# Gated linear attention in blocks of 64 tokens: scores inside groups of four tokens by element products instead of TensorE levels, for three of four batches

**Profile.** The page is one execution under the profiler, slowest core; times in us unless marked ns, Lnnn a source line. Parts: engine busy times, 40 slices in busy tenths (PEclk is TensorE's granted clock), DMA queues, the critical chain, the costliest instruction groups (busy, mean ns, idle before and its releaser), DMA issues.

```text
span 704.4 us, 22554 instructions
## 1 busy us (share of the span) xinstructions
PE 681.0 (97%) x10084; PEld 643.7 (91%) x10084; DVE 435.8 (62%) x747; ACT 252.4 (36%) x516; POOL 262.4 (37%) x242
## 2 busy tenths in 40 slices
PE   3888999999999999999999999999999999999998
PEld 2886899999999999999999899999999999999997
DVE  6986666763987654463787764365498651222875
ACT  2245534342445412122246432212245441121553
POOL 6563565561632342251253324142353220030432
PEclk9999999999999999999999999999999999999999
DMA  8432634322001300202102111101000100000000
GB/s 200 109 90 54 156 116 132 104 58 69 2 2 58 81 22 24 69 3 69 26 1 58 47 58 24 47 25 25 25 1 2 36 35 1 1 0 1 1 35 34
DMA packets 22991, 33.46 MB, mean 48 GB/s; under 512 B 3856, under 2 KB 15888, under 8 KB 22896
## 3 DMA queue, kind: packets, MB, share of 16 engines
q1 hardware_dynamic: 21680, 30.07, 15.9%
q10 hardware_dynamic: 1216, 1.97, 1.1%
HBM read 27.31 MB, written 4.72 MB: 45 GB/s over the span
## 4 chain that ended last, share of the span: by engine, by line
PE 93%; issue 3%; POOL 2%; DVE 1%; DMA 1%; ACT 1%; ACTq 0%; POOLq 0%
PE acc L839 8%; PE att L690 7%; PE acc L840 7%; PE acc L844 7%; PE hb L820 7%; PE hb L821 7%; PE hb L822 7%; PE acc L879 5%; PE hb L859 5%; PE hb L861 5%; PE acc L887 5%; PE hb L860 5%; PE acc L880 5%; PE att L737 3%; PE hb L690 1%
## 5 line engine op out<-in xcount | busy, mean ns | idle before, releaser
L1316 DVE SCALAR_TENSOR_TENSOR r_lo<-hb,r_hi 128x386 fp32r<-128x386 f32 (+1 forms) x96 | 53.5, 557 | 177.3 <-ACT r_hi L1034 177.2
L1034 ACT ACTIVATE r_hi<-hb 128x386 fp32r<-128x386 f32 (+1 forms) x96 | 47.2, 492 | 242.6 <-PE hb L822 242.6
L1415 POOL TENSOR_TENSOR k_t<-k_t,blocks 112x512 f32<-112x512 f32 x60 | 82.5, 1377 | 137.9 <-PE att L690 128.7
L1454 POOL TENSOR_TENSOR r_lo<-conv,r_hi 128x384 fp32r<-128x384 f32 x64 | 63.5, 992 | 141.4 <-ACT r_hi L1049 141.4
L839 PE MATMUL acc<-r_hi,w_ch_hi 128*128 128x386 f32 (+1 forms) x288 | 103.1, 358 | 0.0
L820 PE MATMUL hb<-u_hi,w_ch_hi 128*128 128x386 f32 (+1 forms) x288 | 97.7, 339 | 0.0
L821 PE MATMUL hb<-u_hi,w_ch_lo 128*128 128x386 f32 (+1 forms) x288 | 97.5, 338 | 0.0
L840 PE MATMUL acc<-r_hi,w_ch_lo 128*128 128x386 f32 (+1 forms) x288 | 97.3, 338 | 0.0
L822 PE MATMUL hb<-u_lo,w_ch_hi 128*128 128x386 f32 (+1 forms) x288 | 96.9, 337 | 0.0
L1346 DVE SCALAR_TENSOR_TENSOR conv<-hb,convw,conv 128x384 f32<-128x384 f32 x128 | 79.1, 618 | 4.5
L690 PEld LDWEIGHTS att<-q_t,k_t 48*64 48x64 f32 (+5 forms) x3840 | 59.2, 133 | 19.1 <-issue 16.5
(11 more groups left out here) (166 smaller groups left out, 1248.0 us busy)
## 6 DMA issues: line engine op xcount, KB each, us to landing
v_p<-in_vn_dram SPq DMA_DIRECT2D x12, 384.0 KB, 3.9
out_dram<-ostage SPq DMA_DIRECT2D x23, 192.0 KB, 2.3
gates<-in_fT_dram SPq DMA_DIRECT2D x20, 192.0 KB, 3.6
q_t<-in_qT_dram SPq DMA_DIRECT2D x20, 192.0 KB, 3.6
k_t<-in_kT_dram SPq DMA_DIRECT2D x20, 192.0 KB, 3.4
ostage<-in_w_ch_dram SPq DMA_DIRECT2D x14, 192.0 KB, 3.6
conv<-in_w_ch_dram SPq DMA_DIRECT2D x10, 192.0 KB, 3.3
ostage<-in_w_out_dram SPq DMA_DIRECT2D x5, 192.0 KB, 2.6
```

**Timings so far.**

- time of the profiled execution's span: 704.4 us
- measured time, median of 3: 707.08 us
- PE busy: 681.0 us (97%)
- PEld busy: 643.7 us (91%)
- DVE busy: 435.8 us (62%)
- POOL busy: 262.4 us (37%)
- ACT busy: 252.4 us (36%)
- share of PE in the chain that ended last: 93%
- granted TensorE clock: full in all 40 slices of the span

**Task.**

```python
def _attn_ref(q, k, v, f_logit):
    f = 1.0 / (1.0 + np.exp(-f_logit))
    state = np.zeros((B, H, D, D), dtype=np.float32)
    for t in range(S):
        state = f[:, :, t, :, None] * state + np.einsum('bhd,bhe->bhde', k[:, :, t], v[:, :, t])
        y[:, :, t] = np.einsum('bhd,bhde->bhe', q[:, :, t], state)
    return y
# then, for each batch of x = y with 768 rows of 384:
#   u = x + V^T-mix of rank 32 over the tokens;  x2 = u + relu(u @ w_ch1) @ w_ch2
#   h = relu(x2 @ w_in);  g = h * sigmoid(conv3(h));  out = g @ w_out
```

**Patch.** For the nine duos of batches 2 to 4 (`near(n)`), levels 0 and 1 and the diagonal leave TensorE. Instead, q and k are multiplied element by element for the ten pairs (i, j) of tokens with i <= j inside each group of four: VectorE makes the four pairs i = j (one product of 112x1024), GpSimd the other six after the gates are on q and k (112x512, then 112x1024). VectorE sums them over the head dimension by reductions with `apply_transpose`, over turned blocks of 32x32; the parts of the sum lie on different partitions, so 16 DMAs of 32 runs of 128 bytes for each duo bring them together; VectorE adds two parts and, at step st = 4, copies them into the scores under a mask of 4x4 blocks. TensorE begins at st = 2, c = 4. To make room, `state` holds six instead of eight entries for these duos, `k_end` lies in `k_t` (so the load of the next k waits for U instead of T) and `rank_sum` lies in `conv`.

```diff
+def on_pe(n, st):
+    return n < DUOS or st >= 2
+def near(n):
+    return n >= DUOS
...
 # TensorE
-                if st == EVEN:
+                if st == EVEN or not on_pe(n, st) and st < LEVELS:
                     return
...
+                    if near(n) and st == 2:
+                        pe.wait_ge(x_copied, copies(set_before(n)))
                     if (n, st) != (0, 0):
                         k_gated(pe, n, max(st - 1, 0))
                     if st > 0:
                         pe.wait_ge(q_ready, scaled(n, st - 1))
-                        if by_vector(n, st - 1):
+                        if not on_pe(n, st - 1):
+                            pass
+                        elif by_vector(n, st - 1):
                             pe.wait_ge(level_taken, taken(n, st - 1))
...
                 # Y
+                    if near(n):
+                        pe.wait_ge(near_taken, near_duos(n))
...
 # SyncE
+            def move_near(n):
+                sp.wait_ge(near_summed, near_step(n, NEAR_STEPS - 1))
+                if n > DUOS:
+                    sp.wait_ge(near_added, near_duos(n - 1))
+                for i in range(NEAR):
+                    for part in range(4):
+                        sp.dma_start(near_parts[i::NEAR, part, :, :].rearrange("p j g -> p (j g)"),
+                                     near_sums[C // 2 * part:C // 2 * (part + 1), NEAR * i:NEAR * (i + 1), :].rearrange(
+                                         "p j g -> p (j g)")).then_inc(near_moved, 16)
...
-                        if st == T:
+                        if st == U:
                             load_k(n)
...
 # VectorE
+            def sum_near(n, i):
+                if i == 0 and n > DUOS:
+                    dve.wait_ge(near_moved, near_moves(n - 1))
+                    dve.wait_ge(near_taken, near_duos(n - 1))
+                if i == 0:
+                    combos, width = near_sums[:, 0::NEAR + 1, :], WIDE
+                elif i == 1:
+                    combos, width = near_sums[:, 1:12:10, :], WIDE // 2
+                else:
+                    combos, width = near_sums[:].rearrange("p (i j) g -> p i j g", i=NEAR)[:, 0:2, 2:4, :], WIDE
+                made = near_p[:, 0:width].rearrange("p (c g n) -> p c g n", g=GROUPS, n=32)
+                if i == 2:
+                    for first in range(2):
+                        add = nc.vector.tensor_reduce(combos[:, first], made[:, 2 * first:2 * first + 2], AXIS.X, ALU.add,
+                                                      apply_transpose=True)
+                    add.then_inc(near_summed, 1)
+                else:
+                    nc.vector.tensor_reduce(combos, made, AXIS.X, ALU.add, apply_transpose=True).then_inc(near_summed, 1)
...
+            def take_near(n):
+                if n == DUOS:
+                    dve.wait_ge(masks_ready, 5)
+                dve.wait_ge(near_moved, near_moves(n))
+                parts = near_parts[:].rearrange("p (par two) j g -> p par two g j", two=2)
+                sums = near_sums[:].rearrange("p c g -> p (c g)")[:, 0:BLOCKS * NEAR]
+                nc.vector.tensor_tensor(sums.rearrange("p (par g j) -> p par g j", par=2, j=NEAR),
+                                        parts[:, :, 0], parts[:, :, 1], ALU.add).then_inc(near_added, 1)
+                dve.wait_ge(near_added, near_duos(n))
+                dve.wait_ge(y_done, outputs(set_before(n)))
+                nc.vector.copy_predicated(scores[set_of(n)]..., first_mask[:]..., sums...).then_inc(near_taken, 1)
...
+            def near_attention(n, st):
+                i = set_of(n)
+                q, k = q_t[q_of(n)][0:PR, :], k_t[i][0:PR, :]
+                if st == EVEN:
...
+                    nc.vector.tensor_tensor(near_p[0:PR, :].rearrange("p (four n) -> p four n", four=4), fours(q), fours(k),
+                                            ALU.mult).then_inc(selves_ready, 1)
...
+                    nc.vector.tensor_tensor(even, even, split_blocks(gates[i][0:PR, :], 1)[:, :, 0, 0],
+                                            ALU.mult).then_inc(q_ready, 1)
+                    sum_near(n, 0)
+                    return
+                dve.wait_ge(near_made, 2 * (n - DUOS) + st + 1)
+                dve.wait_ge(pairs_ready, paired(n, 0))
+                if st == 0:
+                    odd = split_blocks(q, 1)[:, :, 1, 0]
+                    nc.vector.tensor_tensor(odd, odd, products(gates[i], blocks[i], 1), ALU.mult).then_inc(q_ready, 1)
+                else:
...
+                    view = split_blocks(q, 2)[:, :, 1, :]
+                    nc.vector.tensor_tensor(view, view, block_product(products(gates[i], blocks[i], 1), 2, 0),
+                                            ALU.mult).then_inc(q_ready, 1)
+                sum_near(n, st + 1)
...
 # GpSimd
-                    pool.wait_ge(level_done, levels(n, st))
+                    if on_pe(n, st):
+                        pool.wait_ge(level_done, levels(n, st))
+                    elif st == 1:
+                        make_near(n, 1)
+                        pool.wait_ge(near_made, 2 * (n - DUOS) + 2)
...
+            def make_near(n, i):
+                q, k = fours(q_t[q_of(n)][0:PR, :]), fours(k_t[set_of(n)][0:PR, :])
+                pool.wait_ge(k_ready, gated(n, 0))
+                pool.wait_ge(near_summed, near_step(n, i))
+                if i == 0:
+                    nc.gpsimd.tensor_tensor(near_p[0:PR, 0:WIDE // 2].rearrange("p (c n) -> p c n", c=2), q[:, 1::2], k[:, 0::2],
+                                            ALU.mult).then_inc(near_made, 1)
+                    return
+                pool.wait_ge(q_ready, scaled(n, 0))
+                made = near_p[0:PR, :].rearrange("p (i j n) -> p i j n", i=2, j=2)
+                nc.gpsimd.tensor_tensor(made, q[:, 2:4]...broadcast_to([PR, 2, 2, WIDE // 4]),
+                                        k[:, 0:2]...broadcast_to([PR, 2, 2, WIDE // 4]), ALU.mult).then_inc(near_made, 1)
```

More of the change, by code:

```diff
@@ L7 @@
 ACT = mybir.ActivationFunctionType
+AXIS = mybir.AxisListType
 F32 = mybir.dt.float32
@@ L35 @@
 PR = 112
-STATES = 8
+STATES, EARLY_STATES = 6, 8
+NEAR = 4
+NEAR_STEPS = 3
+TAKE_AT = 4
 QUADRANTS = [(par, ch) for par in range(2) for ch in range(2)]
@@ L109, in schedule @@
         if b == 0:
-            order += [("rank", 0, DUOS - 1), ("rank_split", 0), ("att", DUOS, 0), ("level0_q", DUOS)]
+            order += [("rank", 0, DUOS - 1), ("rank_split", 0), ("att", DUOS, 0)]
             order += [("mix", 0, i) for i in range(CT)] + [("piece", FIRST + i) for i in range(3)] + [("level0", DUOS)]
@@ L183, in by_vector @@
     return st < LEVELS - 2 or (st == LEVELS - 2 and n >= DUOS)
+def on_pe(n, st):
+    return n < DUOS or st >= 2
 SELF_AT = numbered(lambda t: t[0] == "att" and t[2] == EVEN)
-LEV_AT = numbered(lambda t: t[0] == "att" and 0 <= t[2] < LEVELS)
+LEV_AT = numbered(lambda t: t[0] == "att" and 0 <= t[2] < LEVELS and on_pe(t[1], t[2]))
 SCALED_AT = numbered(lambda t: t[0] == "att" and t[2] < LEVELS)
-TAKEN_AT = numbered(lambda t: t[0] == "att" and t[2] >= 0 and by_vector(t[1], t[2]))
+TAKEN_AT = numbered(lambda t: t[0] == "att" and t[2] >= 0 and by_vector(t[1], t[2]) and on_pe(t[1], t[2]))
 QUARTER_AT = numbered(lambda t: t[0] == "att" and t[2] == LEVELS - 2 and not by_vector(t[1], t[2]))
@@ L197, with near_step, near_duos @@
 Y_AT = numbered(lambda t: t[0] == "att" and t[2] == Y)
+def near(n):
+    return n >= DUOS
+def near_step(n, i):
+    return NEAR_STEPS * (n - DUOS) + i + 1
+def near_duos(n):
+    return n - DUOS + 1
 def selves(n):
@@ L375, in bass_gla_lowrank_mix_ffn_gated_conv_ffn @@
         conv = sb("conv", [P, 2, HALF])
+        rank_sum = conv[0:RANK, 0, :]
         ostage = sb("ostage", [P, 3, DM])
@@ L396, in bass_gla_lowrank_mix_ffn_gated_conv_ffn, with state_at, k_end_of @@
         hb = psum("hb", [P, RING, 512])
+        def state_at(n, i):
+            if n >= DUOS:
+                return state[:, i % STATES]
+            i %= EARLY_STATES
+            return state[:, i] if i < STATES else early_state[:, i - STATES]
+        def k_end_of(n):
+            return k_t[set_of(n)][:, 0:EW]
         duo_banks = [att[:, 0:2, :], acc[:, 0:2, :], hb[:, 1:3, :]]
@@ L449, in gates_bank, with near_moves, fours @@
             return acc[0:PR, 2, :] if u == 0 else hb[0:PR, 0, :]
+        def near_moves(n):
+            return 16 * 4 * NEAR * near_duos(n)
+        def fours(ap):
+            return ap.rearrange("p (n four) -> p four n", four=4)
         def self_products(n):
@@ L607, in _ @@
                         load_f(DUOS)
[L608 removed]
+                    elif st == U:
                         load_k(DUOS)
@@ L613, in _ @@
                     n, st = task[1] + 1, task[2]
+                    if st == 2:
+                        move_near(task[1])
                     if n == DUOS + 1 and st == 0:
@@ L712, in attention @@
```

(53 more changed lines are left out.)

46 lines of the change are left out of this document (31 added, 15 removed).

**Predicted.** TensorE was taken to bound the kernel wherever the change acts: 3.0 us per duo, 27 us for nine duos, would come off, less 4 to 5 us of waits at level 2, giving 684.5 us, between 677 and 695.

**After the run.** Slower: a run takes 4.2% more time than it did.

The kernel became slower: 738.33 us (730.37 to 740.2, four runs) against 706.62 us, a ratio of 1.0417 with a 95% interval of 1.0363 to 1.0471. 684.5 us had been forecast.

What follows compares the result with a forecast made beforehand.

Steps and rivals of the forecast that it cites:

- TensorE bounds the kernel, so what leaves it comes off the end: On TensorE, removing the diagonal and levels 0 and 1 saves 3.0 us per duo, 27 us for nine, unless new waits appear.
- The transfers have two to three slots before they are wanted: Between making the partial sums and their use, the transfers were allowed two to three slots; no time was given for them.
- I allow 0.5 us of wait at level 2 per duo: TensorE's wait at level 2, with product, sum and gated k passing between VectorE and GpSimd: 4 to 5 us in all.
- sum to product to gated k: Serial way between VectorE and GpSimd without TensorE's pacing, claimed about as long as the two slots it has.
- some 4 us a duo: On GpSimd, the new work was put at some 4 us per duo.
- VectorE's own sum: On VectorE, per duo: 0.7 us wider product, 3.4 reductions, 0.3 adding, one 0.86 us copy gone; 3.5 us more.
- off the path: VectorE's 3.5 us more per duo falls mostly where it idles 169.3 us before making r_lo, so costs no time.
- The way to the other side: VectorE, in order, blocks on GpSimd's products or transfers, making r_lo and conv late: over 3 us per duo, about 712 us; slower 0.05.

**Why the prediction was wrong.**

**The cause.** (A duo is two units of 128 tokens; the change acts on nine of them. The scores of a level are products on TensorE, which VectorE copies out under a mask before TensorE begins the next level. A hole is a time in which TensorE stands idle.) The change did take 23.4 us of work off TensorE, but gave it 35.9 us more of standing still and, behind these holes, 21.5 us of lower clock: -23.4 + 35.9 + 21.5 = 34.0 us, the difference of the profiled spans (738.4 and 704.4). Of the 35.9 us, TensorE waited 16.2 more for the masked copy of a level's scores, held back by the transfers and the take of the new sums, and 9.9 for k at level 2, held back by GpSimd's product; 4.6 more stood once behind VectorE's `r_lo`, for the first duo, and 3.9 before the rank product, which no run took apart. These are chains of operations in series, not too much work: with the sums copied into the scores two steps later, four transfers in place of sixteen, and the second product on VectorE in place of GpSimd, 703.7 us were measured, below the 707.9 us that the kernel before took beside it; with GpSimd's first product ahead of the weight pieces as well, 697.8 us (ratio 0.9880, 0.9855 to 0.9905), although every product, sum and byte moved was still there.

**"TensorE bounds the kernel, so what leaves it comes off the end": right as a start.** With the new products, reductions, copies and transfers shrunk to a few columns or none, the kernel took 686.14 us against 706.17 for the kernel before. So the levels are worth 20 us in time; their work fell by 25.0, and 5.6 came back as idle time and clock even then. The forecast had 27.

**"The transfers have two to three slots before they are wanted": this step failed, and it was the largest one.** The sixteen transfers were never priced. SyncE took 10.4 to 12.0 us a duo to issue them. In one duo, read step by step, the last one was there 12.6 us after the sums were made, while VectorE came for them after 11.4. VectorE stood 14.3 us in all for the last to land, and the copy for level 4, which TensorE needs before level 5, came behind that and behind the take (the addition and masked copy of the new sums): 18.2 us of TensorE's waits, against 2.0 at that place in the kernel before. With four transfers the kernel took 725.46 us, with the sixteen but the take two steps later 719.22, with both 713.97, against 738.33. Room in slots says nothing as long as the transfers are not priced, and they must be early for VectorE's order, in which something that TensorE wants comes behind them, and not only for the output that reads them.

**"I allow 0.5 us of wait at level 2 per duo": failed in size.** The way was seen, sum to product to gated k, but GpSimd's products were taken as some 4 us a duo, without a working, and measured 2.2 + 4.2 = 6.3 on average. TensorE waited 9.9 us for k in five waits, up to 3.0 at once, against 4 to 5 us allowed, and the clock behind them comes on top. The reason for the miss is the step of four floats in the operands: on contiguous columns the same products took 1.3 and 2.4 us, near the forecast's 4 in sum, the waits for k fell to 1.0 us, and the kernel took 727.0 us. VectorE made the second one in 2.0 us, and with late take and four transfers in place that move alone gave 10.3 us (713.97 to 703.7). VectorE's own sum was nearly right: reductions 3.2 us a duo (3.4 forecast), the wider product 2.0 us instead of 1.4; in all its busy time rose by 2.6 us a duo (3.5 forecast). What was wrong was to call this off the path because VectorE idles 169.3 us before `r_lo`: in its order the new work stood ahead of copies that TensorE wanted.

**The clock had no term at all.** The forecast took 1.00 of the clock for granted, since the trace of the kernel before shows it in every stretch beside the attention. In that kernel TensorE stood for at most 1.3 us at a time from 60 us on. In the changed one the 7 us behind a hole of 2.22 us read 0.76, and the 8 us with one of 1.50 us read 0.79; over the span the clock went from 0.999 to 0.970. From 60 us on TensorE stood 15 times for 0.8 us or more. Ten of these holes, of 1.50 to 4.59 us, had the half clock behind them, which cost 1.7 us each, three times 2.9 to 3.4. Five had not: 0.87, 1.22, 1.24, 1.26 and 2.99 us. So the length of a hole alone does not decide, and what else does, no run shows: with four transfers, waits of 2.16 and 2.05 us for the masked copy had the half clock behind them, and in the run without transfers waits of the same length had not. With late take and four transfers, filling the holes at level 2 with products nobody reads gave TensorE 23.9 us more of work, and the kernel took only 4.65 us longer: between the profiled executions 13.4 us of idle time went, and the clock rose from 0.983 to 0.992. The Trainium skill ("TensorE: Matmul & The Clock Gate", in Part 1 the section on how the clock's oscillation bites in real kernels) describes a TensorE that waits again and again and runs at the lower level after each wait. The trace agrees for ten of the fifteen waits, with 0.76 and 0.79 in the two stretches above, and not for the other five.

**The way to the other side was named, and priced too low.** The prediction had VectorE blocked in its order by GpSimd's products or by the transfers, at over 3 us a duo and 712 us, with a chance of 5% for slower. VectorE was blocked by both (13.2 us for the second product, 14.3 for the transfers). But what came late was not mainly `r_lo` and the conv, as the prediction had it: `r_lo` cost TensorE 4.6 us, once, and the attention's own scores and k cost 28.1. The idle time was 4.0 us a duo (35.9 / 9), and the clock added 2.4 more (21.5 / 9). A forecast that puts three engines and a transfer queue in series inside two slots of the order should have given that more weight.

**What did not matter.** The kernel before with only the room-making (fewer states, k's end in k's tile, a later load of k) took 708.29 us beside 707.9. And total work was not the limit: the take two steps later, with the same operations on every engine, gave 19.1 us (738.33 to 719.22), while 31 us less work on GpSimd, its second product cut to a quarter of the width, gave 12.2 (726.11 us).

**What to carry to other kernels.**

When work leaves the busiest engine for others, don't add up their busy times: follow one unit of the new work through each engine and queue in order, with its issue time, and ask what else that the busiest engine wants stands behind it. Take a result as late as its reader allows, issue few transfers, and give the serial product to the engine that is fastest at its stride, even if that engine is the busier one. And count a hole in TensorE's work more than once: here 35.9 us of new holes cost another 21.5 us of clock, though single holes cost nothing and others up to 3.4 us.

**What the runs showed of the hardware.**

- A transfer of 4 KB between two tiles, from SyncE's queue, took 0.65 to 0.75 us to issue, so that sixteen took 10.4 to 12.0 us; four of 16 KB with the same runs of 128 bytes took 2.5 to 3.7 us in all, 0.6 to 0.9 each. With four times the bytes a transfer took little more to issue.
- GpSimd's product of 112x1024 took 4.2 us with a step of four floats and 2.4 us without; VectorE's took 2.0 us with the step.
- The reduction with `apply_transpose` ran at about 1.2 to 1.4 ns a column: 128x1024 in 1.24 us, 128x512 in 0.69.
- Holes of 1.5 to 2.5 us in TensorE's work were enough for the granted clock to fall to one half behind them, at a cost of 1.7 us in most cases; but one of 2.99 us in the same execution had no fall behind it, and the same hole of 2.22 us at level 2 cost 1.7 us, 3.4 us or nothing in different duos and runs. The four executions of the changed kernel had clocks of 0.968 to 0.977 and spans of 728.6 to 738.4 us.
